# Moving the sums of a pair's input tiles from VectorE to GpSimd, from the second pair on

**Profile.** How to read it: one execution, slowest core, us unless ns; L and a number is a source line. 1 busy time by engine, 2 the same in 40 slices (tenths; PEclk the granted TensorE clock), 3 DMA queues, 4 the chain that set the end, 5 groups by cost and what they waited for, 6 DMA issues and landing times.

```text
span 2151.6 us, 27748 instructions
## 1 busy us (share of the span) xinstructions
PE 2142.3 (100%) x9613; PEld 1803.1 (84%) x9613; DVE 1419.4 (66%) x2147; ACT 1301.7 (60%) x2205; POOL 321.8 (15%) x471
## 2 busy tenths in 40 slices
PE   9999999999999999999999999999999999999999
PEld 7788888888988888888898888888898888888888
DVE  7676666666866666666557777777786666666654
ACT  6776656666765555554557666666676555455554
POOL 0532121121660000000053000000067000000000
PEclk9999999999999999999999999999999999999999
DMA  8101211111111010110111101101111001010000
GB/s 318 45 24 51 69 50 63 55 57 64 45 62 40 1 39 1 40 37 1 64 40 52 40 1 40 40 1 37 59 45 62 34 6 40 1 40 31 7 20 18
DMA packets 58124, 93.54 MB, mean 43 GB/s; under 512 B 4480, under 2 KB 32640, under 8 KB 57984
## 3 DMA queue, kind: packets, MB, share of 16 engines
q1 hardware_dynamic: 56976, 89.41, 12.2%
q10 hardware_dynamic: 1008, 2.36, 0.3%
HBM read 67.11 MB, written 24.64 MB: 43 GB/s over the span
## 4 chain that ended last, share of the span: by engine, by line
PE 98%; DVE 1%; ACT 0%; DMA 0%; POOL 0%; issue 0%; ACTq 0%; DVEq 0%
PE ring L367 52%; PE acc L367 42%; PE acc L552 2%; PE ring L552 2%; PE ring L613 1%; DMA qk_raw<-k 0%; POOL w L512 0%; ACT w_raw L828 0%; DVE xp L1245 0%; PE ring L579 0%; DVE raw L1237 0%; ACT out_sb L1110 0%; ACT w L842 0%; DVE s_sb L1162 0%; DVE gp L1306 0%
## 5 line engine op out<-in xcount | busy, mean ns | idle before, releaser
L367 PE MATMUL ring<-xp,w 128*128 128x512 f32 (+1 forms) x5040 | 1269.8, 387 | 0.4 <-DVE work L1260 0.3
L367 PEld LDWEIGHTS ring<-xp,w 128*128 128x128 f32 x5040 | 945.7, 188 | 178.8 <-DVE ring L1252 1.3
L367 PE MATMUL acc<-gp,wo 128*128 128x512 f32 (+1 forms) x4032 | 1032.4, 386 | 1.7 <-DVE gp L1306 1.0
L367 PEld LDWEIGHTS acc<-gp,wo 128*128 128x128 f32 x4032 | 756.0, 188 | 146.6 <-DVE gp L1306 3.4
L1260 DVE TENSOR_TENSOR work<-ring,work 128x512 f32<-128x512 f32 (+1 forms) x240 | 163.3, 680 | 244.6 <-PE ring L367 242.9
L975 ACT ACTIVATE gp<-work 128x512 fp32r<-128x512 f32 (+1 forms) x144 | 89.9, 624 | 316.9 <-DVE work L1286 316.9
L1252 DVE TENSOR_TENSOR ring<-ring,work 128x512 f32<-128x512 f32 (+1 forms) x240 | 165.0, 688 | 158.7 <-PE ring L367 157.9
L1306 DVE TENSOR_TENSOR gp<-work,gp 128x512 fp32r<-128x512 f32 (+1 forms) x240 | 169.0, 704 | 101.2 <-ACT gp L975 92.1
L1311 DVE TENSOR_TENSOR gp<-work,gp 128x512 fp32r<-128x512 f32 (+1 forms) x240 | 165.3, 689 | 102.6 <-ACT gp L983 102.6
L906 ACT ACTIVATE work<-ring 128x512 f32<-128x512 f32 (+1 forms) x240 | 141.3, 589 | 106.8 <-PE ring L367 106.6
L900 ACT ACTIVATE ring<-ring 128x512 f32<-128x512 f32 (+1 forms) x240 | 137.5, 573 | 16.2
(11 more groups left out here) (106 smaller groups left out, 1528.3 us busy)
## 6 DMA issues: line engine op xcount, KB each, us to landing
raw<-v_t SPq DMA_DIRECT2D x20, 512.0 KB, 5.1
x_kept<-out_sb SPq DMA_DIRECT2D x20, 512.0 KB, 2.9
raw<-x_kept SPq DMA_DIRECT2D x20, 512.0 KB, 4.9
out_t<-out_sb SPq DMA_DIRECT2D x20, 512.0 KB, 3.0
wo_raw<-w_out SPq DMA_DIRECT2D x28, 256.0 KB, 2.9
qk_raw<-q SPq DMA_DIRECT2D x25, 256.0 KB, 2.7
qk_raw<-k SPq DMA_DIRECT2D x24, 256.0 KB, 2.9
qk_raw<-q SPq DMA_DIRECT2D x14, 384.0 KB, 6.8
```

Source lines behind the costliest of these rows:

```text
L367: ins = nc.tensor.matmul(out, w[c][a], x[c][d], start=first and n == 0, stop=last and n == len(terms) - 1, skip_group_check=True)
```

**Old kernel.**

| | before |
|---|---|
| time, median of 3 | 2153.24 us |
| profiled execution, its own time | 2153.42 us |
| its span | 2151.6 us |
| PE busy | 2142.3 us (100%) |
| VectorE (DVE) busy | 1419.4 us (66%) |
| ScalarE (ACT) busy | 1301.7 us (60%) |
| GpSimd (POOL) busy | 321.8 us (15%) |
| share of PE in the chain that ended last | 98% |
| granted TensorE clock, mean | 1.0 |

**Reference program.**

```python
def _attn_ref(q, k, v, tau):                      # B=2, N=6016, C=256, float32
    qn = q / (norm(q, axis=1) + 1e-06); kn = k / (norm(k, axis=1) + 1e-06)
    s = kn.transpose(0, 2, 1) @ qn / tau          # 256 x 256 per batch
    a = exp(s - s.max(-1)); a /= a.sum(-1) + 1e-09
    return v @ a

x = attn_out.reshape(12032, 256)
h = x @ w_in                                      # 256 -> 2048
x = (h - tanh(h)) @ w_out                         # 2048 -> 256
gate = sigmoid(x @ w_gate)                        # 256 -> 1536
val = x @ w_val
out = (gate * val) @ w2_out                       # 1536 -> 256
```

**Patch.**

`sum1` to `sum4` are now also written for GpSimd, with the same waits and the same semaphore, and a function `sums` calls them there for pairs 1 to 23, at the head of GpSimd's work for a quad, before `combine7`, `lo7`, `wo_lo` and `group_acc` of that quad. The calls in VectorE's quads are gone; VectorE keeps its own four for the first pair.

```diff
@@ block.gpsimd
+            def sum1(g):
+                cols = width(layer(g)[2])
+                pool.wait_ge(raw_loaded, 32 * (g + 1))
+                if g > 0:
+                    pool.wait_ge(x_lo_done, 7 * g)
+                pool.tensor_tensor(stmp[:, 0:cols], raw[:, 1, 0, 0:cols], raw[:, 1, 1, 0:cols], ALU.add).then_inc(sums_made, 1)
+
+            def sum2(g):
+                cols = width(layer(g)[2])
+                pool.wait_ge(sums_made, 4 * g + 1)
+                if g > 0:
+                    pool.wait_ge(x_lo_done, 7 * g + 3)
+                pool.tensor_tensor(second_sum(g), stmp[:, 0:cols], raw[:, 0, 0, 0:cols], ALU.subtract).then_inc(sums_made, 1)
+
+            def sum4(g):
+                cols = width(layer(g)[2])
+                pool.wait_ge(x_lo_done, 7 * g + 2)
+                pool.wait_ge(sums_made, 4 * g + 2)
+                pool.tensor_tensor(raw[:, 0, 1, 0:cols], raw[:, 0, 1, 0:cols], second_sum(g), ALU.subtract)\
+                 .then_inc(sums_made, 1)
+
+            def sum3(g):
...
+            def sums(Q):
+                n = Q.g + 1
+                if n < ALL_PAIRS and Q.q == (1 if Q.ph == "A" else 2):
+                    sum1(n)
+                if n < ALL_PAIRS and Q.q == (4 if Q.ph == "A" else 6):
+                    sum2(n)
+                if n < ALL_PAIRS and Q.q == (6 if Q.ph == "A" else 9):
+                    sum4(n)
+                    sum3(n)
+
...
             for Q in quads:
+                sums(Q)
                 for n in units_at(Q):
                     combine7(*n)
                     lo7(*n)
@@ block.vector, hidden_quad
-                if Q.q == 1:
-                    sum1(n)
                 if 2 <= Q.q <= 5:
                     x_lo(n, Q.q - 2)
-                if Q.q == 4:
-                    sum2(n)
-                if Q.q == 6:
-                    sum4(n)
-                    sum3(n)
@@ block.vector, gated_quad
-                if nxt and Q.q == 2:
-                    sum1(n)
...
-                if nxt and Q.q == 6:
-                    sum2(n)
-                if nxt and Q.q == 9:
-                    sum4(n)
-                    sum3(n)
```

More of the change, by code:

```diff
@@ L530, in group_acc @@
                             .then_inc(qk1_acc_done, 2 // group_count(g))
+            def sum1(g):
[17 more added lines that the diff above has]
+            def sum3(g):
+                cols = width(layer(g)[2])
+                pool.wait_ge(sums_made, 4 * g + 3)
+                pool.tensor_tensor(raw[:, 1, 0, 0:cols], raw[:, 0, 0, 0:cols], raw[:, 1, 0, 0:cols], ALU.subtract)\
+                 .then_inc(sums_made, 1)
+            def sums(Q):
[7 more added lines that the diff above has]
+                    sum3(n)
             wo_lo(0, "A", 0)
```

**Estimate beforehand.** The prediction took TensorE to bound the kernel, busy 2142.3 of 2151.6 us. It summed 2153.2 + 2 x 5.2 + 1.9 + 0.5 - 1 = 2165 us, range 2158 to 2171.

**Outcome.** Change in run time: +0.85%.

The kernel with the change takes 2171.09 us (median of 5 runs, 2170.9 to 2172.36) against 2153.24 us before (5 runs beside them), a ratio of 1.0085 with a 95% interval of 1.0073 to 1.0096. It is 17.9 us slower, where 11.8 us were forecast, and 0.1 us above the range of 2158 to 2171.

What follows compares the result with a forecast made beforehand.

Steps and rivals of the forecast that it cites:

- The main cause: Layer A's quad 4: `sum2` waits for `x_lo` ahead of `combine7`, delaying `hi7`, tanh11, tile11, c22 and so TensorE.
- 5.2 us to the sixth pair of layer A in each batch: Layer A's sixth pair: TensorE stalls about 3.2 us from quad 4 plus 2 us from quad 6, in each batch.
- 3.2 us for `sum2` in quad 4: Sixth pair, layer A: `hi7` 4.2 us late, c22 1.0 us ahead of its matmuls, so TensorE stalls about 3.2 us.
- 2 us for `sum4` and `sum3` in quad 6: Sixth pair, layer A: they add some 3 us to a GpSimd cycle with about 1 us to spare, worth 2 us.
- For batch 0's first pair it gave 1.9 us: Layer A's first pair, batch 0: the same wait makes `hi7` 3.1 us late, a TensorE stall of 1.9 us.
- 4.2 us late in the sixth pair: Layer A, quad 4: `x_lo` ends at 562.41, then `sum2` and `combine7` run, so `hi7` starts near 566.5.
- 1.0 us of that was to be covered: Sixth pair, layer A: c22 ended 1.0 us before the matmuls that need it (556.23 to 557.24).
- not 3.1: Layer A's first pair, batch 0: `hi7` 3.1 us late, from 118.71 plus 1.4 plus 2.5 against 119.55.
- elsewhere GpSimd is mostly idle and the sums are in time: Away from the places named in layers A and B, GpSimd's sums were to cost nothing.
- put at nothing because no unit is made there: Quad 6 of batch 0's first pair: no unit there, so no loss was added to the 1.9 us.
- 0 to 2 us allowed: Layer B: units meet `sum1`, and in its last pair `sum2`, with little to spare; 0 to 2 us in all.
- small waits of TensorE that a shorter VectorE program would remove: TensorE where VectorE made it wait briefly: a gain of at most 1 or 2 us, entered as 1 us.

**Why the prediction was right in its main cause and too low in its size.**

**The main cause was the one forecast.** Sums that GpSimd makes ahead of `combine7` hold up ScalarE's high parts of the weights (`hi7`). Behind `hi7` in ScalarE's program stands the tanh of the next quad, then VectorE's operations that need it, c22 among them, an addition that the quad's last product on TensorE waits for. 12.1 of the 17.9 us came that way, in layer A's first pair of batch 0 and the sixth pair of both batches. In the sixth pair of batch 0 GpSimd idles 3.57 us ahead of `sum2`, ScalarE waits 2.78 us for `combine7`, and TensorE 1.55 us for c22. With `sum2` alone moved behind `combine7` the kernel took 2162.75 us instead of 2171.09. With `sum2` alone given back to VectorE it took 2159.66 us: a single one of the four sums, the one that waits for VectorE's `x_lo`, carries 11.4 of the 17.9 us (8 us by this way, and 3 us by the one below, where it pushes other work back). The sums' work as such is cheap elsewhere: with GpSimd making them only during the four middle pairs of each layer, 16 pairs of 23, the kernel took 2156.2 us.

**The terms that held, and the luck in them.** The prediction gave 5.2 us to the sixth pair of layer A in each batch, of which 3.2 us for `sum2` in quad 4 and 2 us for `sum4` and `sum3` in quad 6. The traces show 5.1 and 4.7 us in all, with 2.9 and 3.0 us at quad 5 and 2.2 and 1.9 us at quad 7. For batch 0's first pair it gave 1.9 us; the step at quad 5 was 2.07 us. But the 3.2 us were the difference of two numbers that were both too high. `hi7` was to start 4.2 us late in the sixth pair, and 1.0 us of that was to be covered, because c22 had ended that much ahead of its matmuls. In the trace of batch 0 `hi7` started 2.9 us late: `x_lo` ended 0.6 us sooner against the same point of the quad, and `combine7` took 1.97 us where 2.5 to 3.0 were assumed, as VectorE did nothing beside it. And nothing was covered: TensorE lost 1.55 us at c22 and the rest up to the end of quad 5, 2.87 us in all, since ScalarE's whole work on the quad ran 2.9 us late. In the first pair `hi7` was 2.5 us late, not 3.1, and 2.07 us were lost.

**The step that failed.** It was the sentence that elsewhere GpSimd is mostly idle and the sums are in time, which put everything away from the units of weights at nothing. The sums were in time for the engines that read them, but they slowed VectorE's own operations beside them. In the second to fifth pairs of layer A in batch 0 GpSimd also adds squares for the second batch. `sum2` holds one set of these back by its wait, and then `sum2`, two sets, `sum4` and `sum3` run in one piece of 10.4 us, far into quad 5. VectorE's operations with two SBUF inputs took 1.20, 1.18 and 1.78 us there instead of 0.69. That is 2.1 us more, where the last of them (`lo12`) had ended 1.17 us ahead of its matmuls before, and TensorE waited. That cost 3.1 us. With `sum4` and `sum3` issued one quad later in these pairs alone, the loss there went to 0.1 us and the kernel took 2168.6 us. The same pairs of batch 1, which have the sums but no squares, lost 0.1 us in all.

**Smaller terms.** The first pair of layer A lost a further 0.5 us at quad 6, put at nothing because no unit is made there: `lo12` took 1.78 us beside `sum4` and `sum3`, and TensorE waited for it. Layer B, with the quads beside it, got 0.5 us in the sum, with 0 to 2 us allowed, and came to 2.1 us. 0.6 us of it lie in the first pair of B in each batch; in batch 0 `sum2`, `sum4` and `sum3` run back to back behind the last unit and one of VectorE's operations takes 1.78 us instead of 0.69. 0.3 us lie in B's second pair and 0.6 us in the first pair of A in batch 1; their cause is open. Off went 1 us for small waits of TensorE that a shorter VectorE program would remove; that gain did not show, and no pair of the kernel became shorter by more than 0.2 us. So 11.8 us forecast became 17.9: about 3.1 from the middle pairs, 1.6 around B, 1 from the gain that was not there, and 0.7 in the first pair, less 0.6 in the sixth pairs, which is 5.8 of the 6.1 us. The rest is the 0.2 us by which the profiled execution was late before the first quad, and rounding.

**What stays open.** The 2.2 us that `sum4` and `sum3` cost at a unit of weights in the sixth pair were read from the trace, as 2.6 us of their own time and 0.6 us of slowing less the 0.55 us that `combine7` had to spare and the 0.5 us by which it became shorter; no run took the slowing away alone. With all sums behind `combine7` the kernel took 2161.64 us, where 2158.5 were expected: the stalls at quads 5 and 7 went in the sixth pairs, but `lo7` and the next `combine7` came later and 1.3 us returned in layer B's first quad. Neither of the two orders tried hid two sums of 1.3 us in a stretch where GpSimd had about 1 us to spare a quad; a third one was not tried.

**What to carry to other kernels.**

Before work goes to an engine that is idle on average, write down what stands behind it in that engine's program, and what the new work waits for. A 1.3 us operation whose input comes at the end of a quad costs its successors that whole wait, so it belongs behind everything that is already ready. Check the target engine's spare time in the stretch and not over the span: GpSimd was busy for 15% of the span, and had about 1 us free a quad exactly where the units are made. Count the work's neighbours too: in the trace of this kernel VectorE's operations with two SBUF inputs that began beside a GpSimd operation ended about half a microsecond after that one, and not sooner. That mattered where VectorE led TensorE by about 1 us. And when a forecast comes out right, compare its parts with the trace as well: here two of them were wrong by about 1 us each and cancelled.

**What the hardware showed.**

An addition of 128x512 fp32 from and to SBUF took GpSimd 1.30 us in the median (the 23 calls of L550 and of L556 each) and VectorE 0.69 us. The Trainium skill, page "GPSIMD Engine Reference", section 3.1, gives about 2.6 cycles an element for a two-input operation, which by the 1.2 GHz of its section 1 is an estimate of 1.11 us for 512 elements without dispatch; this case's trace agrees in size, with 1.30 us.

The two engines hold each other up, in both directions, and the trace of after shows how much. From 100 us on, 130 of VectorE's operations with two SBUF inputs (the low parts `lo11`, `lo12`, `lo21`, `lo22` and `x_lo`, tile22, and the second gate product of layer B) began while a GpSimd operation had 0.15 us or more to run. All 130 ended 0.48 us (448 columns) to 0.56 us (512 columns) after the end of that GpSimd operation, and took up to 1.78 us; those that met no GpSimd operation took 0.61 to 0.69 us. So the delay was what the GpSimd operation still had to run, less about 0.14 us. `lo12` above began at 212.11 beside `sum3`, which ended at 213.34, and itself ended at 213.89. The other way round, the 27 sums that began during such a VectorE operation took 1.47 to 1.77 us and ended 1.00 to 1.16 us after its end, while the 51 that met none took 1.15 to 1.31 us. VectorE's operations with one input in PSUM were not held up: 210 of them ran beside a GpSimd operation and took 0.61 to 0.70 us.

Over the whole run VectorE lost 92 operations of 0.69 us, 63 us of work, but its busy time fell from 1419.4 to 1381.2 us, by 38 us only. The other 25 us are its remaining operations grown longer; `lo12` alone grew from 169.0 to 182.2 us over its 240 calls. The Trainium skill, page "SBUF — State Buffer", section "Who interferes with whom", says that a VectorE instruction with two SBUF inputs contends with a GpSimd instruction that reads SBUF, and that one with at most one SBUF input, outside its 2-port performance modes, does not; the 1.78 us and the 0.68 us here agree.
